# Fourier transform, mixture of experts and channel mix in one kernel: order of the first loads and waits, and the last tile by token groups

**Profile.** The page is one execution under the profiler, slowest core; times in us unless marked ns, Lnnn a source line. Parts: engine busy times, 40 slices in busy tenths (PEclk is TensorE's granted clock), DMA queues, the critical chain, the costliest instruction groups (busy, mean ns, idle before and its releaser), DMA issues.

```text
span 1518.4 us, 29616 instructions
## 1 busy us (share of the span) xinstructions
PE 1470.5 (97%) x10894; PEld 1403.0 (92%) x10894; DVE 1006.2 (66%) x1765; ACT 884.3 (58%) x1706; POOL 250.5 (17%) x225
## 2 busy tenths in 40 slices
PE   6998889999999999999999879999999999999998
PEld 6887789999999999999999878999999998999998
DVE  4767776866666666666666456767576767667673
ACT  1654475666656666566665455656565656556563
POOL 2146436722311111111111100000000000000000
PEclk8999999999999999999999979999999999999999
DMA  8225366887656665666556111110111101010100
GB/s 245 67 76 156 107 215 236 292 291 275 216 214 233 224 213 208 212 230 231 211 208 214 64 42 56 29 55 28 52 31 32 51 28 55 28 55 28 55 14 28
DMA packets 64339, 201.47 MB, mean 133 GB/s; under 512 B 14246, under 2 KB 40725, under 8 KB 55576
## 3 DMA queue, kind: packets, MB, share of 16 engines
q1 hardware_dynamic: 54392, 175.42, 34.4%
q0 software_dynamic: 9888, 25.28, 4.5%
HBM read 160.44 MB, written 42.06 MB: 133 GB/s over the span
## 4 chain that ended last, share of the span: by engine, by line
PE 91%; DVE 3%; DMA 2%; ACT 1%; issue 1%; SPq 1%; POOL 1%; POOLq 0%; DVEq 0%; ACTq 0%
PE ps L570 78%; PE ps L596 4%; PE ps L630 3%; PE ps L697 1%; PE ps L578 1%; PE ps L619 1%; PE ps L620 1%; DMA we_raw<-w_e 1%; POOL rows L1252 1%; DVE we L1074 0%; SPq L486 0%; DMA tau_b<-tau 0%; DVE k2f L1209 0%; DMA moe<-yo,ids 0%; DVE k_split L1202 0%
## 5 line engine op out<-in xcount | busy, mean ns | idle before, releaser
L570 PE MATMUL ps<-we,ht 128*128 128x256 f32 x2640 | 330.5, 284 | 1.6 <-DVE ht L1144 1.6
L570 PE MATMUL ps<-xgt,we 128*128 128x256 f32 x2640 | 322.9, 282 | 4.6 <-DVE we L1074 3.8
L570 PEld LDWEIGHTS ps<-xgt,we 128*128 128x128 f32 x2640 | 317.5, 189 | 5.3 <-issue 4.2
L570 PEld LDWEIGHTS ps<-we,ht 128*128 128x128 f32 x2640 | 319.8, 188 | 2.5 <-DVE ht L1144 2.2
L570 PE MATMUL ps<-w_split,k_split 128*128 128x256 f32 x2304 | 280.5, 283 | 0.1
L570 PEld LDWEIGHTS ps<-w_split,k_split 128*128 128x128 f32 x2304 | 278.2, 192 | 0.3 <-DVE k_split L1202 0.3
L1074 DVE TENSOR_TENSOR we<-we_raw,we 128x1024 fp32r<-128x1024 f32 x220 | 263.3, 1217 | 16.7 <-ACT we L767 16.7
L1144 DVE SCALAR_TENSOR_TENSOR ht<-ps,ht 128x512 fp32r<-128x512 f32 x220 | 146.2, 684 | 192.3 <-ACT ht L825 192.2
L570 PE MATMUL ps<-x_split,w_split 128*128 128x512 f32 x1152 | 268.7, 393 | 4.4 <-DVE x_split L1196 4.4
L570 PEld LDWEIGHTS ps<-x_split,w_split 128*128 128x128 f32 x1152 | 216.7, 190 | 49.1 <-DVE x_split L1196 4.8
L897 ACT ACTIVATE relu<-ps 128x512 f32<-128x512 f32 x192 | 115.0, 599 | 205.2 <-PE ps L570 205.2
(11 more groups left out here) (134 smaller groups left out, 1285.7 us busy)
## 6 DMA issues: line engine op xcount, KB each, us to landing
we_raw<-w_e SPq DMA_DIRECT2D x55, 2048.0 KB, 8.4
xg<-rows SPq DMA_DIRECT2D x55, 258.0 KB, 2.7
xin<-x SPq DMA_DIRECT2D x16, 768.0 KB, 5.8
xm<-moe SPq DMA_DIRECT2D x24, 512.0 KB, 3.9
out<-yc SPq DMA_DIRECT2D x24, 512.0 KB, 3.2
rows<-tailc SPq DMA_DIRECT2D x9, 258.0 KB, 2.9
moe<-yo,ids POOLq DMA_INDIRECT x110
f<-c_f SPq DMA_DIRECT2D x1, 1664.0 KB, 16.9
```

The lines of the kernel that those rows point to most:

```text
L570: ins = mm(o, a(i), b_(k), start=first_ and n == 0, stop=last_ and n == 2)
```

**Starting point.**

| what | us |
|---|---|
| median of 3 runs | 1517.86 (1515.67 to 1519.12) |
| the profiled execution's own time | 1520.16 |
| its span | 1518.4 |
| TensorE busy | 1470.5 (97% of the span) |
| VectorE busy | 1006.2 (66%) |
| ScalarE busy | 884.3 (58%) |
| mean granted TensorE clock | 0.986 of full speed |

**Reference program.**

```python
def reference(x, ...):                         # x: 4 x 3072 x 256, float32
    y = np.fft.fft(np.fft.fft(x, axis=1), axis=2).real      # over 3072, then over 256
    x = y.reshape(12288, 256)
    xn = x / (norm(x) + 1e-6);  en = emb / (norm(emb) + 1e-6)     # emb: 8 x 256
    logits = xn @ en.T / tau
    expert = argmax(logits);  gate = softmax(logits)[expert]
    x = gate * (relu(x @ w1[expert]) @ w2[expert])          # w1: 8x256x1024, w2: 8x1024x256
    xprev = x shifted by one token within each sequence
    k = relu((mu_k * x + (1 - mu_k) * xprev) @ w_k)         # w_k: 256 x 1024
    v = (k * k) @ w_v                                       # w_v: 1024 x 256
    return sigmoid((mu_r * x + (1 - mu_r) * xprev) @ w_r) * v     # w_r: 256 x 256
```

**Modification.** At the front, the first quarter of x follows f1 directly and in two halves with a semaphore each; the identity, index tables and tau come behind it, g_tab and f2 later, and f3 is split into its first 4 steps and the rest. TensorE waits per table. It makes three products on a zeroed buffer before its first real one, and ScalarE copies one element early. The product of the expert embeddings is cut in two parts, made after the sixth and the seventh chunk of the first 24-point part. At the end, the last tile's value products go to four banks, one for each 128 tokens, and each is multiplied and stored by itself.

```diff
--- before.py
+++ after.py
@@ -56,6 +56,9 @@
 NB = B * S // BT + E - 1
 TIERS = ((0, 17), (17, 38))
 LEAD = 17
+WARM = 3
+F3_FIRST = 4
+LAST_BANK = (6, 7, 0, 1)
 XB = (0, 1, 2, 0)
 TH = N2 // 2
 IN_FFT = 12
@@ -164,6 +167,7 @@
         pos = sb("pos", [P, T], I32)
         idc = sb("idc", [P, N2])
         zrow = sb("zrow", [1, D])
+        warm = sb("warm", [1, 1])
         tailc = sb("tailc", [P, HB, ROW])
         tail_at = sb("tail_at", [1, E], I32)
         cnt = sb("cnt", [1, E])
@@ -280,6 +284,9 @@
 
 
         s_tab = sem("s_tab")
+        s_f1 = sem("s_f1")
+        s_f3 = sem("s_f3")
+        x_first = sem("x_first")
         s_emb = sem("s_emb")
         s_fft = sem("s_fft")
         s_split = [sem(f"s_split{n}") for n in range(2)]
@@ -417,18 +424,21 @@
                 sp.dma_start(xg[s].rearrange("p j c -> p (j c)"),
                              rows[bass.ds(r, BT), :].rearrange("(p j) c -> p (j c)", j=HB)).then_inc(gathered[s], 16)
 
-            sp.dma_start(f1[:], tab["c_f1"]).then_inc(s_tab, 16)
+            sp.dma_start(f1[:], tab["c_f1"]).then_inc(s_f1, 16)
+            x0 = x[0].rearrange("(p g) d -> p g d", g=G)
+            sp.dma_start(xin[0:KP, 0:GC, :], x0[:, 0:GC, :]).then_inc(x_first, 16)
+            sp.dma_start(xin[0:KP, GC:2 * GC, :], x0[:, GC:2 * GC, :]).then_inc(x_in[0], 16)
             sp.dma_start(emb_in[0:E, :], emb).then_inc(s_emb, 16)
-            load_x(0, 0)
-            sp.dma_start(g_tab, tab["c_g"]).then_inc(s_g, 16)
             for dst, src in ((ident, "c_ident"), (iota_e, "c_iota_e"), (iota, "c_iota")):
                 sp.dma_start(dst[:], tab[src]).then_inc(s_tab, 16)
             sp.dma_start(tau_b[:], tau.partition_broadcast(P)).then_inc(s_tab, 16)
             load_x(0, 1)
+            load_x(0, 2)
+            sp.dma_start(g_tab, tab["c_g"]).then_inc(s_g, 16)
+            load_x(0, 3)
             sp.dma_start(f2[:], tab["c_f2"]).then_inc(s_fft, 16)
-            load_x(0, 2)
-            load_x(0, 3)
-            sp.dma_start(f3[:], tab["c_f3"]).then_inc(s_fft, 16)
+            sp.dma_start(f3[:, 0:F3_FIRST], tab["c_f3"][:, 0:F3_FIRST]).then_inc(s_fft, 16)
+            sp.dma_start(f3[:, F3_FIRST:NK], tab["c_f3"][:, F3_FIRST:NK]).then_inc(s_f3, 16)
             for dst, src in ((idc, "c_id"), (before, "c_before"), (ones, "c_ones"), (tri, "c_tri")):
                 sp.dma_start(dst[:], tab[src]).then_inc(d_tab, 16)
             for m_, v in ((0, mu_k), (1, mu_r)):
@@ -507,6 +517,12 @@
                     sp.wait_ge(c_xs, t * 2 + 2)
                     load_c(t + 2, s)
                 sp.wait_ge(c_y, t + 1)
+                if isinstance(t, int) and t == NT - 1:
+                    for j in range(J):
+                        sp.wait_ge(c_y, t + (j + 1))
+                        sp.dma_start(out_flat[t * TC + j * P:t * TC + (j + 1) * P, :], yc[s][:, j, :]
+                                     ).then_inc(c_out[s], 16)
+                    return
                 sp.dma_start(out_flat[bass.ds(t * TC, TC), :].rearrange("(j p) c -> p j c", j=J), yc[s]
                              ).then_inc(c_out[s], 16)
 
@@ -519,22 +535,22 @@
                     step(tt * 2 + (2 + s), s)
             for t in range(NT - 2, NT):
                 step(t, t % 2)
-            for n in range(2):
-                sp.wait_ge(c_out[n], 16 * NT // 2)
+            sp.wait_ge(c_out[0], 16 * NT // 2)
+            sp.wait_ge(c_out[1], 16 * (NT // 2 - 1 + J))
 
 
         @block.tensor
         def _(pe):
             mm, tp = nc.tensor.matmul, nc.tensor.transpose
-            pe.wait_ge(s_tab, 16 * 5)
-
-            def experts():
-
-
+            def experts_a():
+
+                pe.wait_ge(s_tab, 16 * 4)
                 pe.wait_ge(e_step, 5)
                 for c in range(DC):
                     last = tp(ps[:, 7, c * E:(c + 1) * E], emb_in[0:E, c * P:(c + 1) * P], ident[0:E, 0:E])
                 last.then_inc(e_t, 1)
+
+            def experts_b():
 
                 pe.wait_ge(e_done, 1)
                 pe.wait_ge(s_g, 16)
@@ -578,11 +594,20 @@
                         last = tp(ps[:, 6, c * BT + j * P:c * BT + (j + 1) * P], xg[s][:, j, c * P:(c + 1) * P], ident[:])
                 last.then_inc(m_xtr, 1)
 
+            pe.wait_ge(s_zero, 1)
+            for n in range(WARM):
+                mm(ps[:, 7, 0:2 * P], ab_buf[2][:, 0, 0:P], ab_buf[2][:, 0, 0:2 * P], start=True, stop=True)
+            pe.wait_ge(s_f1, 16)
             for b in range(B):
 
                 for c in range(NC):
+                    if b == 0 and c == 0:
+                        pe.wait_ge(x_first, 16)
+                    if b == 0 and c == 1:
+                        pe.wait_ge(x_in[0], 16)
                     if c % 2 == 0:
-                        pe.wait_ge(x_in[c // 2], 16 * (b + 1))
+                        if b or c:
+                            pe.wait_ge(x_in[c // 2], 16 * (b + 1))
                         pe.wait_ge(s_pad, c // 2 + 1)
 
                     if c < 2:
@@ -597,13 +622,14 @@
                                       xin[:, c * GC + g, dc * P:(dc + 1) * P], f1[:],
                                       start=True, stop=True)
                     last.then_inc(pair_ready[c % 2], 1)
+                    if b == 0 and c == 5:
+                        experts_a()
+                    if b == 0 and c == 6:
+                        experts_b()
                     if b and c == 4:
                         rank_a(b - 1)
                     if b and c == 6:
                         rank_b(b - 1)
-
-                if b == 0:
-                    experts()
 
                 def feature_dft(k2):
 
@@ -624,6 +650,8 @@
                 def sequence_dft(k2):
 
                     pe.wait_ge(ab_ready[k2 % 2], ab_count(k2, b))
+                    if b == 0 and k2 == F3_FIRST:
+                        pe.wait_ge(s_f3, 16)
 
                     pe.wait_ge(eo_ready, b * NK + max(k2 - 1, 0) + PRIME)
                     for m_ in range(2):
@@ -717,12 +745,14 @@
                 last.then_inc(c_r, 1)
                 pe.wait_ge(c_kl, (t + 1) * FC)
                 wait(pe, c_y, t)
+                final = isinstance(t, int) and t == NT - 1
                 for j in range(J):
+                    o = ps[:, LAST_BANK[j], 0:D] if final else ps[:, 6 + j // 2, (j % 2) * D:(j % 2 + 1) * D]
                     for f in range(FC):
-                        last = mm3(ps[:, 6 + j // 2, (j % 2) * D:(j % 2 + 1) * D],
-                                   lambda i: k_split[:, i, f, j * P:(j + 1) * P],
+                        last = mm3(o, lambda i: k_split[:, i, f, j * P:(j + 1) * P],
                                    lambda k: wv[k][:, f, :], f == 0, f == FC - 1)
-                last.then_inc(c_v, 1)
+                    if final or j == J - 1:
+                        last.then_inc(c_v, 1)
 
             tile_t(0, 0)
             for t in range(2):
@@ -755,6 +785,7 @@
             copy = nc.scalar.copy
             prime(act, r_exp, ab_ready[0], eo_ready, ss_done)
             act.wait_ge(s_zero, 2)
+            copy(warm[:], zrow[:, 0:1])
 
             def exponential(b):
                 act.wait_ge(r_step, (b + 1) * R_STEPS + R_EXP)
@@ -936,7 +967,7 @@
 
             v.memset(ab_buf[2][:], 0.0).then_inc(s_zero, 1)
             v.memset(zrow[:], 0.0).then_inc(s_zero, 1)
-            dve.wait_ge(s_tab, 16 * 5)
+            dve.wait_ge(s_tab, 16 * 4)
             v.reciprocal(tau_inv[:], tau_b[:]).then_inc(s_zero, 1)
             dve.wait_ge(s_zero, 3)
             for n in range(2):
@@ -1094,8 +1127,10 @@
                     last.then_inc(z_done[c % 2], 1)
                     if b and c == 5:
                         norm(b - 1)
+                    if b == 0 and c == 4:
+                        experts_a()
                 if b == 0:
-                    experts()
+                    experts_b()
                 for st in range(NK + 1):
                     if st < NK and st % 2 == 1:
                         copy_ab(dve, copy, st, b).then_inc(ab_ready[1], 1)
@@ -1212,9 +1247,14 @@
                 low_k(t, FC - 1)
                 if not isinstance(t, int) or t + 1 < NT:
                     tile_v(t + 1, 1 - s)
-                dve.wait_ge(c_v, t + 1)
                 dve.wait_ge(c_sig, t + 1)
                 wait(dve, c_out[s], t // 2 * 16)
+                if isinstance(t, int) and t == NT - 1:
+                    for j in range(J):
+                        dve.wait_ge(c_v, t + (j + 1))
+                        v.tensor_tensor(yc[s][:, j, :], ps[:, LAST_BANK[j], 0:D], sig[:, j, :], ALU.mult).then_inc(c_y, 1)
+                    return
+                dve.wait_ge(c_v, t + 1)
                 v.tensor_tensor(yc[s].rearrange("p (n j) d -> p n (j d)", n=2), ps[:, 6:8, :],
                                 sig.rearrange("p (n j) d -> p n (j d)", n=2), ALU.mult).then_inc(c_y, 1)
```

**Predicted.** TensorE was taken to bound the kernel: 7.1 us at the start, 1 from the clock and 1.3 at the end sum to 9.4 us less, rounded down to 1509.0 us, 8 times in 10 between 1505.0 and 1513.5.

**After the run.** Run time stayed within half a per cent, down by 0.35%.

| what | before, us | after, us |
|---|---|---|
| median of 11 runs each | 1518.6 (1515.67 to 1524.72) | 1515.39 (1510.33 to 1517.08) |
| ratio, 95% interval | | 0.9965 [0.9949, 0.9982] |
| span of the profiled execution | 1518.4 | 1515.3 |
| its mean granted clock | 0.986 | 0.984 |
| last TensorE product to the end of the span | 4.7 | 2.6 |

By the ratios the change makes the kernel 0.35% faster in the first series and 0.47% in the second, that is 5.3 us (interval 2.7 to 7.7) and 7.1 us (5.2 to 9.1). The forecast was 9.4 us, above both.

The account below looks back on a forecast made before the run.

Parts of the forecast that it names:

- the sum: Whole kernel: gains of 7.1, 1 and 1.3 us make 9.4 us less, rounded down to 1509 us.
- the start: Front of the kernel: feature products start near 26 us instead of 33.06, 7.1 us less.
- the clock: After the first gap before the feature products: half-clock loss of about 1.4 us against 2.6, 1 us more gained.
- the end: Last tile: smaller last multiply and smaller last transfer, together 1.3 us less.
- VectorE's chain of operations on the embeddings: First 24-point part: limits the gain from an early start; ends near 10.5 us instead of 12.40.
- the fourth chunk: First 24-point part: needs VectorE's first sums; estimated at 12 us instead of 17.6.
- the part: First 24-point products at the front: end near 23 us instead of 26.46.
- three products on zeros: Kernel start: run before TensorE's first real products, which were estimated to start near 4.7 us.
- The premise that what the start and the end lose is paid in full: Whole kernel: TensorE bounds it, so all time lost at start and end counts in the total.
- The last multiply: End of the kernel: a quarter's size, about 0.4 us instead of 1.23.
- the smaller transfer: End of the kernel: last transfer, 3.4 us from issue to the span's end, carries 128 KB instead of 512.
- The way to the other side: First part: TensorE waits, eight chunks and expert products run at half clock, adding 14.2 + 1.8 us, 1525 us; slower 0.02.

Follow-up runs that it names:

- the second series: The changed kernel measured again, five runs, against 17 runs of the kernel before: 1513.17 us, ratio 0.9953.
- a variant whose clock held: The changed kernel with the product of the expert embeddings put back behind the first 24-point part: 1512.40 us, ratio 0.9950.

**Why the prediction held in direction and missed in size.**

**Outcome.** The change was forecast at 9.4 us less, 1509 us, in a range of 1505 to 1513.5. It measured 0.9965 times the kernel before, about 1512.5 us on the base on which the forecast was made, inside the range; the median in its own series, 1515.39 us, stands above it, beside a base of 1518.6. The gain was 5.3 us in that series and 7.1 in a second, so the range held by its width and not by the sum. The main cause of the gain is the earlier start: the feature products began at 27.32 us in place of 33.06, and the changed front alone measured 6.4 us less than before. Of the sum, the start gave 1.4 us less than forecast, the clock nothing instead of 1, the end 0.7 more: 7.7 us in place of 9.4. What is missing below 7.7 us, 2.4 us in one series and 0.6 in the other, is within the intervals, at the edge of the first. In the profiled pair it is 4.7 us, and there most of it is TensorE's clock: behind waits that both kernels have, it fell to its lower level at 173 to 180 us and at 353 to 365 us in the changed kernel alone, and for longer in 200 to 215 us, and the 5.7 us of lead were 0.2 us at 365 us.

**The start, forecast 7.1 us, measured 5.7.** It was right that VectorE's chain of operations on the embeddings and the sums behind it, for which the fourth chunk of the 24-point part waits, would set the pace, and not the first transfer: the chain ended at 10.8 us, where 10.5 was forecast. Two estimates were short. The first sums took until 12.40 us, so that the fourth chunk began at 12.5 us, not 12.0 (the third had waited for x's second quarter until 10.50 us, and was done just before). And the last chunk took 2.77 us, not 1.8, because the clock fell in it. So the part ended at 24.6 us, not 23. Issuing x's second quarter earlier and moving the embeddings back cured the wait for x and still started the features a us later, at 28.39 us: VectorE has 3 us of embeddings and 1.5 us of sums per chunk to do, in any order. In four profiles with the new start as it is, the features began between 26.99 and 27.77 us, so a lead of 5.3 to 6.1 us is what this start gives.

**The pieces of the start.** The forecast let three products on zeros ahead of the first chunk count for a TensorE at full pace. Without them the features started at 27.41 us in place of 27.32. Of ten profiles with them two had a shorter first chunk (2.2 us in one of the changed kernel) and eight the 3.5 us that it takes without them, so that no gain from them is shown. Moving the expert products into the part started the features 1.8 us earlier (29.12 us without it); in the total it was 1.8 us as well when the clock was kept up (1506.92 against 1505.11 us), but with runs that overlap. The rest, about 4 us, falls to the order of the loads and the waits per table; these two were not tried apart.

**The clock, forecast 1 us more: the step that failed.** The forecast said that the clock would fall behind the wait before the feature products as before, and counted one stretch at half clock, the one at the start, as shorter: 1.4 us of loss in place of 2.6. It took all others as given. In the pair of profiles the first stretch gave nothing: after the first feature product the clock was at half for about 5.8 us (27.3 to 33.1 us), where 5.2 us had been read for the kernel before, and the lead was 5.74 us at that product and 5.63 in batch 2. And the others did not stay as they were. The wait of 2.2 us before the feature products of batch 4, the last of the four sequences, left the clock at 1.00 in the kernel before and took it down in the changed one: 1.4 us. The first expert blocks lost 0.9 us more, and behind waits near 350 us another 1.5; at the change of stage 0.85 us came back. That is 2.9 of the 4.7 us lost in this pair. The Trainium skill, page "TensorE: Matmul & The Clock Gate", Part 1, says of the slow products at a kernel's start that their number is "run-variable", for one and the same kernel. The trace agrees: the first chunk took 2.2 us in one profile of the changed kernel and 3.5 in the other. Here it holds beyond the start too: the changed kernel's eleven timed runs lay between clocks of 0.984 and 0.990 and their times followed at 1.2 us per 0.001. The Trainium skill, the same page, in its section "HAM oscillation — how this bites in real kernels", has the clock fall in waits for transfers; the waits behind which it fell here were for VectorE's sums as well.

**That it was mainly the clock, and not a wait that takes the lead back,** is borne out by keeping TensorE busy in those waits with products that nothing reads. The kernel before fell from 1521.26 to 1512.22 us by them alone, the changed one to 1505.11, at clocks of 0.995 and 0.996. In the profiles of these two the lead was 5.6 us at the first feature product and still 4.9 at the last tile; without the unused products it was 5.7 and 1.1. This rests on one profile of each kernel: the difference in time with the unused products, 7.1 us, is that of the second series without them. Waits took a part: TensorE stood 1.26 us in place of 0.85 near 247 us, and 2.5 us in place of 1.6 in 337 to 353 us, both for split halves that VectorE makes of rows and weights, 1.3 us together, in both profiles of the changed kernel nearly alike. The premise that what the start and the end lose is paid in full held in this sense: with the clock kept up the spans of the two profiles differ by 6.9 us, of 7.6 gained at start and end.

**What stays open** is why the clock of the changed kernel falls behind batch 4. Of seven profiles with the new start and without unused products at that place, six had the fall and one had not; the kernel before and the one with the new end alone had none. Over the timed runs the clock was not lower with the change (0.9882 on average over five, against 0.9879 over 17 of the kernel before), so that a lasting cost of the change in the clock is not shown. The profile shows nothing that tells these apart, and nothing was tried that shifts a kernel's work by a fraction of these times alone.

**The end, forecast 1.3 us, measured 2.0.** The last multiply went from 1.23 to 0.42 us, as forecast (0.4). What the smaller transfer saves was put too low: 512 KB took 3.4 us from issue to the end of the span, and with 128 KB the whole remainder behind the last product is 2.6 us in place of 4.7, so about 1.2 us came from the smaller transfer, where 0.5 was allowed. With the new end alone the kernel measured 0.9993 [0.9983, 1.0003]: the 2.0 us are seen in the traces only.

**The way to the other side,** TensorE at half clock through the whole first part for 16 us more, did not come: in the profile only the last chunk, of 2.77 us, and the first, of 2.2, took over 2.1 us.

**What to carry to other kernels.**

When TensorE is the bound, list not only its waits but the granted clock behind each: here a wait of 2 us cost up to 1.4 us more afterwards, sometimes, and the runs of one kernel, whose times followed the clock, spread by 7 us. Where a few microseconds are to be measured, keep the clock up in both kernels (here by unused products in the waits, written to a bank that no other engine reads at that time), take several runs of each, and read a move of 1 or 2 us from the traces: here one of 1.8 us still lay within the scatter of five runs. And the same products gained more than the change did: 46 at the change of stage, 32 in four waits and 12 before the first expert block took the changed kernel from 0.9953 (0.9965 in the first series) to 0.9865 of the kernel before.

**What the runs showed of the hardware.**

- The clock fell behind some waits of 2.2 us for VectorE's sums and not behind others of the same length in the same program: in the kernel before behind those of batches 2 and 3, not behind that of batch 4. From batch 2's features to batch 3's the changed kernel took 46.8 us, and 45.3 in a variant whose clock held. Shorter waits could do it too: at 353 us, behind two of 0.72 and 0.75 us, the next 36 passes took 6.07 us in the changed kernel, where they took 4.58 in the kernel before, behind two of 0.40 and 0.75.
- It fell while TensorE was nearly always issuing, too: behind 16 passes of eight columns (1.88 us), the following chunk took 2.77 us in place of 2.02. In the second profile of the same kernel it took 2.00. That the few columns are the reason is not shown.
- At the change of stage, with TensorE idle for 7.3 and 4.4 us, the clock was at half for 13.7 us in the changed kernel and 17.1 in the kernel before, and the other way round in a second profile of the changed kernel (17.1) and in the kernel with the new end alone (13.7); with 46 unused products there it stayed at 1.00, and that kernel measured 1506.52 us.
